# Layer 2 by Strassen's seven products on two thirds of the width, in 3 groups of 1024 tokens

### What does this kernel compute?

```python
h = np.maximum(np.maximum(x @ w1, x @ w2), x @ w3)      # layer 1, 384 -> 768
x = h @ w_out                                           # 768 -> 384
rms = np.sqrt(np.mean(x * x, axis=-1, keepdims=True) + 1e-06)
xn = x / rms * rms_g                                    # layer 2
g = xn @ w_gate                                         # 384 -> 1536
silu = g * (1.0 / (1.0 + np.exp(-g)))
val = xn @ w_val                                        # 384 -> 1536
return (silu * val @ w_out).astype(np.float32)          # 1536 -> 384
```

### Which lines change?

Layer 2 works on 3 groups of 1024 tokens, each two halves of 512. A unit is one group with one f, 36 in all. Of the three chunks of the width, the first two, the two halves of the tokens and the pair gate and value form a 2 x 2 by 2 x 2 product, which is computed by seven products of sums (m1 to m7); the third chunk is computed plainly (four products, b31 and b32 against gate and value). Five sums and differences of weights (with the four plain blocks, 9 per f) are formed by GpSimd and split anew in every group of tokens; sums of tokens (5 of 9 blocks) are formed by GpSimd once per group. The products accumulate in two PSUM banks X and Y; partial sums that two outputs need are copied out (ScalarE takes m5, VectorE m2) and added back by VectorE. Both halves have three banks for the projection's sums. The squares for the norm are added on GpSimd; blocks 0 to 4 are squared in layer 1's last group. The instructions of all 36 units are written out, without loops. Outputs are staged in x2 in place of xraw. `unit` in the diff is TensorE's order of one unit; `strassen` issues the three matmuls of one product, `three` those of the projection.

```diff
-GV = 2 * KC * P
-NEAR = F2 // 2
-STAGE = 4
+QW = 6 * P
+MIX = 9 * P
+NS = TOK // (2 * GT2)
+UNITS = NS * F2
+DEPTH = 4
+PAIR = 2 * DM
...
+MIXES = ("a11", "a22", "a13", "a23", "a5", "a1", "a2", "a7", "a6")
+ORDERS = [("m2", "b31", "m5", "b32", "m1", "m3", "m4", "m6", "m7")] + [("m5", "m2", "m3", "m4", "b32", "b31", "m1", "m6", "m7")] * 2
+PLAIN = {"m2": (0, 0), "m5": (1, 1), "b31": (2, 0), "b32": (2, 1)}
+SUMS = {"m1": ((0, 0), (1, 1)), "m3": ((0, 1), (1, 1)), "m4": ((1, 0), (0, 0)), "m6": ((0, 0), (0, 1)), "m7": ((1, 0), (1, 1))}
...
+            def add_squares(b, step):
+                total = rms[:, b % 4, :]
+                if step == 0:
+                    pool.wait_ge(squared, KC * b + 2)
+                    if b >= 4:
+                        pool.wait_ge(normed, KC * (b - 3))
+                    first, second = (xraw[:, 0, :], xraw[:, 1, :]) if b < 5 else (xt[:, 0, :], xt[:, 1, :])
+                    nc.gpsimd.tensor_tensor(total, first, second, ALU.add).then_inc(sum_ready, 1)
+                else:
+                    pool.wait_ge(squared, KC * b + 3)
+                    pool.wait_ge(sum_ready, 2 * b + 1)
+                    nc.gpsimd.tensor_tensor(total, total, xraw[:, 0, :] if b < 5 else xt[:, 0, :], ALU.add).then_inc(sum_ready, 1)
+            def sum_mixes(n):
+                pool.wait_ge(gv_loaded[n % 2], 16 * (n // 2 + 1))
+                wait(pool, gv_lo, n)
+                q = wst[:, n % 2, :]
+                nc.gpsimd.tensor_tensor(wsum[:, 0:KC * P], q[:, 0:KC * P], q[:, P:4 * P], ALU.add)
+                nc.gpsimd.tensor_tensor(wsum[:, KC * P:], q[:, 2 * P:4 * P], q[:, 0:2 * P], ALU.subtract).then_inc(gv_summed, 1)
+            def low_mixes(n):
+                pool.wait_ge(gv_hi, n + 1)
+                nc.gpsimd.tensor_tensor(first_four(Wl, n), raw_four(n), first_four(Wh, n).bitcast(F32), ALU.subtract)
+                pool.wait_ge(gv_sum_hi, n + 1)
+                pool.wait_ge(gv_summed, n + 1)
+                nc.gpsimd.tensor_tensor(mixed(Wl, n)[:, 4 * P:], wsum[:], mixed(Wh, n)[:, 4 * P:].bitcast(F32),
+                                        ALU.subtract).then_inc(gv_lo, 1)
+            def low_out(p):
+                pool.wait_ge(wo_hi, p + 1)
+                nc.gpsimd.tensor_tensor(out_pair(Wl, p), wos[:].rearrange("p (g c) -> p g c", g=2),
+                                        out_pair(Wh, p).bitcast(F32), ALU.subtract).then_inc(wo_lo, 1)
+            def sum_tokens(s, name):
+                n = summed(s, name)
+                (c, i), (d, j) = SUMS[name]
+                pool.wait_ge(normed, KC * 2 * (s + 1))
+                if n > 2:
+                    before = [(t, x) for t in range(NS) for x in ORDERS[t] if x in SUMS][n - 3]
+                    pool.wait_ge(mix_ready, made(*before))
+                nc.gpsimd.tensor_tensor(xt[:, (n - 1) % 2, :], x2[:, c, tokens(2 * s + i)], x2[:, d, tokens(2 * s + j)],
+                                        ALU.subtract if name in ("m3", "m4") else ALU.add).then_inc(xt_ready, 1)
+            add_squares(0, 0)
+            add_squares(0, 1)
+            sum_mixes(0)
+            add_squares(1, 0)
+            add_squares(1, 1)
+            low_mixes(0)
+            sum_mixes(1)
+            add_squares(2, 0)
+            add_squares(2, 1)
+            add_squares(3, 0)
+            add_squares(3, 1)
+            low_out(0)
+            sum_tokens(0, "m1")
+            sum_tokens(0, "m3")
+            add_squares(4, 0)
+            add_squares(4, 1)
+            low_mixes(1)
+            sum_tokens(0, "m4")
+            sum_tokens(0, "m6")
+            sum_tokens(0, "m7")
+            sum_mixes(2)
+            for m in range(UNITS):
+                s, f = divmod(m, F2)
+                if m == 0:
+                    add_squares(5, 0)
+                    add_squares(5, 1)
+                if s + 1 < NS and f == F2 - 1:
+                    sum_tokens(s + 1, "m1")
+                if m + 2 < UNITS:
+                    low_mixes(m + 2)
+                if m + 3 < UNITS:
+                    sum_mixes(m + 3)
+                if s == 0 and f % 2 == 0 and f // 2 + 1 < F2 // 2:
+                    low_out(f // 2 + 1)
+                if s + 1 < NS:
+                    if f == F2 - 3:
+                        sum_tokens(s + 1, "m3")
+                    if f == F2 - 2:
+                        sum_tokens(s + 1, "m4")
+                    if f == F2 - 1:
+                        sum_tokens(s + 1, "m6")
+                        sum_tokens(s + 1, "m7")
...
+            def strassen(m, bank, weight, name, first=False):
+                s, f = divmod(m, F2)
                 if f == 0:
-                    wait(pe, out_copied, KC * g)
+                    pe.wait_ge(mix_ready, made(s, name))
+                at, spot = MIXES.index(weight) * P, SPOTS[s][name]
+                hi, lo, xhi, xlo = mixed(Wh, m)[:, at:at + P], mixed(Wl, m)[:, at:at + P], spots_h[spot], spots_l[spot]
+                nc.tensor.matmul(bank, hi, xhi, start=first, stop=False, skip_group_check=True)
+                nc.tensor.matmul(bank, hi, xlo, start=False, stop=False, skip_group_check=True)
+                return nc.tensor.matmul(bank, lo, xhi, start=False, stop=True, skip_group_check=True)
+            def project2(m, half, d):
+                s, f = divmod(m, F2)
+                if d == 0:
+                    pe.wait_ge(prod_lo[half], m + 1)
+                    if s == 0 and f % 2 == 0:
+                        pe.wait_ge(wo_lo, f // 2 + 1)
+                if f == 0:
+                    if s > 0:
+                        pe.wait_ge(out_copied[half], KC * (s - 1) + d + 1)
+                    elif half == 0:
+                        pe.wait_ge(x2_copied, KC * NG)
+                    else:
+                        pe.wait_ge(sqrt_ready, 6)
+                o = out_at(f) + d * P
+                three(acc[half][d], Wh[:, o:o + P], Wl[:, o:o + P], hh[:, half, :], hl[:, half, :], f == 0, f == F2 - 1,
+                      GT2).then_inc(out_done[half], 1)
+            def unit(m):
+                pe.wait_ge(gv_lo, m + 1)
+                wait(pe, g1_taken, m)
+                strassen(m, X_b, "a5", "m5", first=True).then_inc(m5_ready, 1)
+                wait(pe, v2_ready, m)
+                strassen(m, Y_b, "a2", "m2", first=True).then_inc(m2_ready, 1)
+                if m == 0:
+                    project(NG - 1, F1 - 1)
+                else:
+                    project2(m - 1, 1, 0)
+                pe.wait_ge(m5_taken, m + 1)
+                strassen(m, X_b, "a11", "m3").then_inc(m3_ready, 1)
+                pe.wait_ge(m2_taken, m + 1)
+                strassen(m, Y_b, "a22", "m4").then_inc(m4_ready, 1)
+                if m > 0:
+                    project2(m - 1, 1, 1)
+                pe.wait_ge(m3_taken, m + 1)
+                strassen(m, X_b, "a13", "b32").then_inc(g2_ready, 1)
+                pe.wait_ge(m4_taken, m + 1)
+                strassen(m, Y_b, "a23", "b31").then_inc(v1_ready, 1)
+                if m > 0:
+                    project2(m - 1, 1, 2)
+                pe.wait_ge(silu2_ready, m + 1)
+                strassen(m, X_b, "a1", "m1", first=True).then_inc(m1_ready, 1)
+                pe.wait_ge(v1_taken, m + 1)
+                strassen(m, Y_b, "a6", "m6", first=True)
+                strassen(m, Y_b, "a23", "b32").then_inc(w_ready, 1)
+                if m == 0:
+                    mean_square(5)
+                else:
+                    project2(m - 1, 0, 0)
+                pe.wait_ge(m1_taken, m + 1)
+                strassen(m, X_b, "a7", "m7")
+                strassen(m, X_b, "a13", "b31").then_inc(g1_ready, 1)
+                if m > 0:
+                    project2(m - 1, 0, 1)
+                    project2(m - 1, 0, 2)
+            pe.wait_ge(h_copied, F1 * NG)
+            pe.wait_ge(max2, F1 * NG)
+            for m in range(UNITS):
+                unit(m)
+            for half in (1, 0):
                 for d in range(KC):
-                    o = f * DM + d * P
-                    product = three(y_b[d], Wh[:, o:o + P], Wl[:, o:o + P], hh[:, f % 2, :], hl[:, f % 2, :],
-                                    f == 0, f == F2 - 1, GT2)
-                    if d == KC - 1 or final:
-                        product.then_inc(out_done, 1)
-
-            def needs_split(kind, f):
-                pe.wait_ge(w_lo, SPLITS.index((kind, f)) + 1)
-
-            def group2(g, par, first=False, last=False):
-                for f in range(F2):
-                    if f + 1 < F2:
-                        if first:
-                            needs_split("gv", f + 1)
-                        gate_val(F2 * g + f + 1, par, f + 1)
-                    elif not last:
-                        gate_val(F2 * (g + 1), 1 - par, 0, KC * (NG + g + 1))
-                    if first:
-                        needs_split("out", f - f % 2)
-                        if f == 0:
-                            pe.wait_ge(x2_copied, KC * NG)
```

(312 more changed lines are left out.)

285 lines of the change are left out of this document (131 added, 154 removed).

### What did one profiled run look like?

How to read it: one execution, slowest core, us unless ns; L and a number is a source line. 1 busy time by engine, 2 the same in 40 slices (tenths; PEclk the granted TensorE clock), 3 DMA queues, 4 the chain that set the end, 5 groups by cost and what they waited for, 6 DMA issues and landing times.

```text
span 850.5 us, 13426 instructions
## 1 busy us (share of the span) xinstructions
PE 842.3 (99%) x5292; PEld 693.4 (82%) x5292; DVE 356.7 (42%) x648; ACT 308.6 (36%) x659; POOL 142.9 (17%) x141
## 2 busy tenths in 40 slices
PE   8999999999999999999999999999999999999998
PEld 6888977777877877888888888888888888888886
DVE  5766645545445444346234322522432342252221
ACT  3745433433434333234444323232332323233222
POOL 4615323224124220022333000000000000000000
PEclk8999999999999999999999999999999999999999
DMA  7823413213213210211220100000000000000000
GB/s 260 270 63 107 116 53 106 63 54 106 62 53 109 61 54 3 82 56 56 60 70 19 38 0 1 1 38 0 1 37 0 0 0 37 0 0 38 1 0 38
DMA packets 43286, 45.00 MB, mean 53 GB/s; under 512 B 3520, under 2 KB 37376, under 8 KB 43232
## 3 DMA queue, kind: packets, MB, share of 16 engines
q1 hardware_dynamic: 43136, 44.21, 16.6%
q10 hardware_dynamic: 96, 0.05, 0.0%
HBM read 38.35 MB, written 4.72 MB: 51 GB/s over the span
## 4 chain that ended last, share of the span: by engine, by line
PE 97%; DVE 1%; DMA 1%; SPq 0%; issue 0%; POOL 0%; ACT 0%; DVEq 0%; POOLq 0%
PE h_b L436 12%; PE h_b L437 11%; PE h_b L438 11%; PE h2y_b L436 9%; PE h2y_b L437 9%; PE h2y_b L438 9%; PE y_b L437 6%; PE y_b L436 6%; PE y_b L438 6%; PE at_b L399 3%; PE at_b L422 3%; PE at_b L438 3%; PE at_b L437 3%; PE at_b L436 3%; PE at_b L417 1%; PE at_b L430 1%
## 5 line engine op out<-in xcount | busy, mean ns | idle before, releaser
L436 PE MATMUL h_b<-xh,Wh 128*128 128x512 f32 (+1 forms) x354 | 134.2, 379 | 1.5 <-DVE Wl L925 1.4
L437 PE MATMUL h_b<-xl,Wh 128*128 128x512 f32 (+1 forms) x354 | 131.2, 370 | 0.0
L438 PE MATMUL h_b<-xh,Wl 128*128 128x512 f32 (+1 forms) x354 | 130.7, 369 | 0.0
L795 ACT CAST hh<-hB 128x512 fp32r<-128x512 f32 x72 | 44.7, 621 | 163.8 <-DVE hB L1066 161.3
L790 ACT ACTIVATE hA<-h_b 128x512 f32<-128x512 f32 x72 | 43.1, 598 | 124.9 <-PE h_b L438 124.8
L437 PE MATMUL y_b<-hl,Wh 128*128 128x512 f32 (+1 forms) x226 | 85.7, 379 | 0.0
L436 PE MATMUL y_b<-hh,Wh 128*128 128x512 f32 (+1 forms) x226 | 85.7, 379 | 0.0
L438 PE MATMUL y_b<-hh,Wl 128*128 128x512 f32 (+1 forms) x226 | 85.6, 379 | 0.0
L1066 DVE TENSOR_TENSOR hB<-h2y_b,hA 128x512 f32<-128x512 f32 x36 | 24.9, 692 | 137.7 <-PE h2y_b L438 137.7
L436 PEld LDWEIGHTS h_b<-xh,Wh 128*128 128x128 f32 x354 | 66.6, 188 | 14.8 <-issue 2.7
L438 PEld LDWEIGHTS h_b<-xh,Wl 128*128 128x128 f32 x354 | 66.6, 188 | 11.7
(11 more groups left out here) (161 smaller groups left out, 1550.4 us busy)
## 6 DMA issues: line engine op xcount, KB each, us to landing
kbuf<-in_kT SPq DMA_DIRECT2D x24, 256.0 KB, 3.5
rbuf<-in_rT SPq DMA_DIRECT2D x24, 256.0 KB, 3.8
knbuf<-in_k SPq DMA_DIRECT2D x24, 192.0 KB, 2.6
vbuf<-in_v SPq DMA_DIRECT2D x24, 192.0 KB, 3.8
x<-in_wA SPq DMA_DIRECT2D x6, 768.0 KB, 7.7
rnbuf<-in_r SPq DMA_DIRECT2D x22, 192.0 KB, 2.4
out_t<-xraw SPq DMA_DIRECT2D x5, 768.0 KB, 3.6
wst<-in_gv SPq DMA_DIRECT2D x6, 384.0 KB, 3.1
```

What stands on the lines that cost most here:

```text
L436: nc.tensor.matmul(bank[:, 0:n], hi, xhi, start=first, stop=False)
L437: nc.tensor.matmul(bank[:, 0:n], hi, xlo, start=False, stop=False)
L438: return nc.tensor.matmul(bank[:, 0:n], lo, xhi, start=False, stop=last)
L795: nc.scalar.copy(hh[:, f % 2, :], hB[:, f % 2, :]).then_inc(g_hi, 1)
```

### How long did it take before?

| | before |
|---|---|
| time, median of 3 (lowest to highest) | 852.4 us (852.08 to 852.79) |
| span of the profiled execution | 850.5 us |
| TensorE matmul busy | 842.3 us, 99%, 5292 matmuls |
| VectorE busy | 356.7 us, 42% |
| ScalarE busy | 308.6 us, 36% |
| GpSimd busy | 142.9 us, 17% |
| share of TensorE in the chain that ended last | 97% |
| mean granted TensorE clock | 0.994 of full speed |

### What was expected?

TensorE alone was taken to bound layer 2. From 852.4 us, minus 24.4 for matmuls, plus 10 for the entry, 2 for group changes and 3 for units, it gave 843 us, between 834 and 853 8 times in 10.

### Faster or slower?

The edit cost 3.8% of the run time.

| | before | after |
|---|---|---|
| time, median | 852.24 us | 884.19 us (883.82 to 884.57, 4 runs) |
| ratio to before | 1 | 1.038, 95% interval 1.0365 to 1.0395 |
| span of the profiled execution | 850.5 us | 882.3 us |
| TensorE matmuls | 5292 | 5184 |
| TensorE busy | 842.3 us, 99% | 831.8 us, 94% |

A forecast was written before the change was run, and what follows sets the result against it.

The forecast's parts named there:

- TensorE's saving: Layer 2: a unit goes from 54 matmuls to 51, so 36 units save 108 matmuls, 24.4 us.
- the price of a unit: Layer 2: VectorE's last addition comes free about 0.4 us before its bank is wanted; 0.1 us a unit, 3 us.
- each change of group: Layer 2, two changes of token group: VectorE has four more splits to do, 1 us each.
- VectorE's load: Layer 2, per unit: twelve added operations of about 0.69 us, 8.3 us, fit into 11.5 us.
- The extra work between the partial sums: Layer 2, VectorE: only four more splits at each of two changes of token group were priced, 1 us each.
- The entry: Start of layer 2: first unit 8 us late and the second 2 us, 10 us.
- The second: Entry to layer 2: last mixes, last block's squares, then Silu, Sqrt, Silu table loads of 1.28 us each delay first units.
- The rival named against the forecast: Layer 2: GpSimd stretches four or five VectorE SBUF operations per unit, 0.7 us and more each unit, 860 us; slower 0.09.
- The sign of it in the profile before: Profile before: VectorE operations in SBUF at 1.09 us against 0.69 us may show stretching while GpSimd runs.
- GpSimd's 1792 columns a unit: Layer 2: two sums and two low parts on GpSimd per unit, 4.3 us at 768 columns in 1.9 us.

### Why was the prediction wrong?

It forecast 843 us (834 to 853, faster with 0.87) and the kernel took 884.2. Point by point:

- **TensorE's saving was right.** 108 matmuls fewer at 0.2267 us are 24.5 us; TensorE's count fell from 5292 to 5184.
- **The step that failed is the price of a unit: 0.1 us each, 3 us in all, and 1 us for each change of group.** Measured were 12.56 us against 11.56 us of matmuls over 34 units, 34 us where 5 were forecast. The step let VectorE's load, twelve operations at 0.69 us or 8.3 us, fit into a unit. In the 25 units with extra work the durations add up to 12.3 us: 10.2 for the twelve operations and 2.1 for work that the sum had at nothing apart from the changes of group. VectorE was busy for 11.6 us of each (neighbouring durations overlap a little), as long as a unit's matmuls take, so every wait of its own made the unit longer. The price of 0.69 us came from operations that had run while GpSimd was idle. In the changed kernel GpSimd works about 5 us in each unit, and VectorE operations with both inputs in SBUF mostly take 1.2 to 1.75 us where they meet it. Two of the twelve do so in practically every unit (1508 ns the subtraction of m2, about 1740 ns the low part of one half), and so does part of the extra work; those with one input in PSUM stay at 0.69. Each ended 0.55 us after the last GpSimd operation that it met.
- **That this is the cause was shown from both sides.** With GpSimd's work on the weights cut to 8 columns and all twelve VectorE operations kept, the time fell from 884.2 to 852.1 us, the subtraction from 1508 to 686 ns, and the loss of the 34 units from 34 to 4 us. With two of VectorE's operations saved by forming m2 + m5 once, and GpSimd left as it was, the time fell to 855.8. In the kernel before, needless GpSimd work stretched the low part from 692 to 1093 ns in the mean and left the product out of PSUM at 690, for at most 3.7 us of time: where VectorE has slack, the same stretch is nearly free.
- **The extra work between the partial sums** (reciprocals, normalising, low parts of the next group's tokens) was thought to fit in. It fits only beside unstretched partial sums: cut to 8 columns it gave 20 us back (864.3), and the last nine units, where there is none, ran at 11.56 us with GpSimd busy in most of them and the same two operations stretched there. What it delays is m1's addition, for which TensorE waited 19.2 us.
- **The entry was underestimated**: 10 us forecast, 8.3 in layer 1's last group and 13.3 in the first unit measured. The first part was not foreseen at all: GpSimd added the squares of block 2 behind the split of the first weights, ScalarE waited 6.5 us for it, and TensorE 5.7 us for the mean square. Swapping GpSimd's order alone gave 4 us (880.1). The second, mixes and squares and Silu behind each other, was named rightly; letting m5's copy overtake two mixes, with the low part of the squares' sum ahead of the reciprocal, gave nothing (886.6), and the whole entry reworked gave 5 us on the changed kernel and 10 us once VectorE had ten operations. Of that difference some 3 us are two spells of the lower clock in the profiled execution of the former.
- **The rival named against the forecast had the mechanism**: VectorE's operations in SBUF stretched by GpSimd, 0.7 us and more a unit, 860 us, with a chance of 0.09. It had four or five of the twelve stretched; two were, and the extra work did the rest. It was also too small by 24 us: the mean loss was 1.0 us a unit, the entry took 22 us and not 10, and its own terms (852.4 - 24.4 + 10 + 36 times 0.7) make 863. The sign of it in the profile before, a mean of 1091 ns for three additions, hid a clearer one. Two of the three took 0.68 us, and the third, which met GpSimd's split (369.05 to 370.89), 1.91 us, with its end 0.56 us after GpSimd's:

```profile
369.54 1.91 DVE L1024 TENSOR_TENSOR ssum<-ssum,sq 128x512 f32<-128x512 f32 x1 [0.57 <-ACT sq L720]
369.05 1.84 POOL L383 TENSOR_TENSOR Xl<-wst,Xh 128x768 fp32r<-128x768 f32 x1 [4.06 <-ACT Xh L711]
```

- **A small slip**: GpSimd's 1792 columns a unit at 1.9 us for 768 are 4.4 us, not 4.3; measured were 5.3, more where GpSimd met VectorE (1.19 against 0.73 us for 256 columns).

The Trainium skill, page "SBUF — State Buffer", section "Who interferes with whom", calls the pair of ports that VectorE and GpSimd share an exclusive lock, and says that a VectorE instruction with two SBUF inputs contends for it with a GpSimd instruction that reads SBUF; one with at most one SBUF input, outside the modes with two ports, does not. This trace agrees: operations that met GpSimd ended 0.54 to 0.56 us after its end, at 1.22 to 1.75 us instead of 0.69, and those with one input in PSUM took 0.69.

Why the change is slower: its saving on TensorE is 24.5 us, and it loses 34 us in layer 2's other units, where VectorE's stretched operations and its extra work together fill the unit (with GpSimd's weight work gone, 30 of the 34 go), and 22 us at the entry. The idea itself pays: with m2 + m5 formed once and the entry reworked the kernel took 845.7 us, and with the second extra operation of a unit behind m1's addition 843.4, 0.9902 (0.9887 to 0.9917) of the kernel before. What stays open: why TensorE's clock fell behind a wait of 2.39 us in one kernel and not in another with the same operations around it, which lengthened two units of the twelve-operation kernel with the reworked entry by 1.6 us each; why three others of it grew by 0.4 to 0.7 us; and how the 3.7 us of the kernel before with GpSimd kept busy divide.

### What carries over to other kernels?

Price a VectorE operation by where its inputs lie and by what GpSimd does at that moment: with both inputs in SBUF add the rest of GpSimd's operation, with one in PSUM nothing. Then add up everything that the engine does in a unit, the work for the next stage too. A group's mean can hide one operation of 1.91 us among three, so look at the single ones. When an algorithm trades matmuls for additions, look for sums that two outputs share before counting what fits: two additions fewer in twelve were worth 28 us here, more than the 24.5 us of matmuls saved. Before moving an operation to a quieter moment, check when its consumer wants it: a low part that was 1 us shorter but 0.12 us late lengthened even the units without extra work by 0.32 us, and with later low parts elsewhere the move cost 10 us.

### What was unexpected of the hardware?

- A late release costs TensorE more than its lateness. The low part ended 0.12 us after TensorE could have used it, and the unit grew by 0.32 us (11.56 to 11.88).
- After waits of 5.4 and 5.7 us TensorE ran its next matmuls at 0.43 us apart instead of 0.23, for about 11 and 6 of them; the profile's row of the granted clock shows 0.86 from 415 to 440 us and 0.83 from 380 to 400, against 1.00 in the stretches after 440 us. The spacing is that of the lower level, 1.2 GHz, and it followed idle time. By 0.2 us for each of the 17, some 3.4 of the 22 us lost at the entry are this.
- Shorter waits do so at some times and not at others. Behind a wait of 2.39 us the reworked entry with twelve operations showed 0.72 (501 to 505 us) and about eight matmuls 0.43 us apart; the kernel with only GpSimd's order swapped showed 1.00 behind a wait of 2.39 us at the same place of the same unit.
- The exclusion works both ways: GpSimd's subtraction over 256 columns took 1.17 to 1.19 us where one of VectorE's with two inputs in SBUF ended inside it, nearly the 1.28 us of 384 columns, and 0.73 us in one place (443.69 us) where VectorE took reciprocals.
- Width does not help an operation that is shut out: with the extra work cut to 8 columns, a subtraction took 0.69 us where it met GpSimd and 0.15 where GpSimd had paused.
